# Attention and two expert layers: when the second batch's key heads are rounded, and x's second half ahead of a low part

### What is the reference?

```python
# attention: batch 2, heads 8, seq 576, head_dim 64, top_k 32
scores = scale * np.matmul(q, k.transpose(0, 1, 3, 2))
kth = np.partition(scores, -top_k, axis=-1)[..., -top_k:-top_k + 1]
scores = np.where(scores >= kth, scores, -1e9)
attn = np.exp(scores - max); attn = attn / (attn.sum + 1e-9)
out = np.matmul(attn, v)            # x: 1152 tokens x 512
# first layer pair, 512 -> 2048 -> 512
h = x @ w_in
g = np.maximum(h, 0.0) + alpha * np.minimum(h, 0.0)
x2 = g @ w_out
# then gates with noise, the best 2 of 8 experts for each token, and
# per expert: maximum(x2 @ w1[e], 0) @ w2[e], weighted and summed
```

### Which lines change?

The eight heads are rounded one to a tile, at the end of the tile in ScalarE's queue (tiles 23, 25 and 28 to 33) where five of them stood ahead of copy_scores. The low part is made after the product of the next tile (tiles 24, 26, 29 to 32 and 34), that of head 6 at the end of tile 33. On GpSimd both halves of x come ahead of low_g in every block with h == 1. On TensorE at tile 34 the transposes of h come ahead of the scores of tile 39.

```diff
--- before.py
+++ after.py
@@ -92,10 +92,9 @@
 Q_HIGH_AT, Q_LOW_AT = {0: 0, 4: 1}, {2: 0, 6: 1}
 
 
-K_HIGH_AT = {22: 0, 24: 1, 29: 2, 30: 4, 31: 6}
-K_HIGH_BEHIND = {29: 3, 30: 5, 31: 7}
-K_LOW_AT = {24: 0, 26: 1, 30: 2, 31: 4, 32: 6}
-K_LOW_BEHIND = {30: 3, 31: 5, 32: 7}
+K_HIGH_BEHIND = {23: 0, 25: 1, 28: 2, 29: 3, 30: 4, 31: 5, 32: 6, 33: 7}
+K_LOW_AT = {24: 0, 26: 1, 29: 2, 30: 3, 31: 4, 32: 5, 34: 7}
+K_LOW_BEHIND = {33: 6}
 
 
 W_HIGH_AT = {4: 0, 5: 1, 6: 2, 7: 3, 8: 4, 9: 5, 14: 6, 15: 7}
@@ -1116,6 +1115,9 @@
                     tile = HEADS * blk + h
                     if not (isinstance(tile, int) and tile == 0):
                         prob_transpose(tile, h, blk)
+                    late_scores = mixed_block and h == 2
+                    if late_scores:
+                        h_transpose(blk - 1, TURN_AT[h])
                     if not (last and h + AHEAD >= HEADS):
                         score_tile(tile + AHEAD, (h + AHEAD) % HEADS, blk + (h + AHEAD) // HEADS,
                                    1 if mixed_block and h + AHEAD >= HEADS else b)
@@ -1125,7 +1127,7 @@
                         h_transpose(blk - 2, REST_TURN_AT[h])
                     if mlp and h == 1:
                         x_transpose(blk - 1)
-                    if mlp and h in TURN_AT:
+                    if mlp and h in TURN_AT and not late_scores:
                         h_transpose(blk - 1, TURN_AT[h])
                     if h % 2 == 0 or h == 1:
                         prob_values(tile, h, blk, mixed_block, b)
@@ -1539,8 +1541,6 @@
                         high_g(blk - 2, REST_HIGH_AT[h])
                     if mlp and h in HIGH_AT:
                         high_g(blk - 1, HIGH_AT[h])
-                    if isinstance(tile, int) and tile in K_HIGH_AT:
-                        second_high_keys(K_HIGH_AT[tile])
                     if not first and not (last and h + AHEAD >= HEADS):
                         copy_scores(tile + AHEAD, h + AHEAD)
                     if h % 2 == 0 and not (last and h + 2 >= HEADS):
@@ -1828,26 +1828,21 @@
                     if isinstance(blk, int) and HEADS * blk + h in K_LOW_AT:
                         pool.wait_ge(pool_prob, HEADS * blk + h + 1)
                         low_keys(1, K_LOW_AT[HEADS * blk + h])
+                    if mlp and h == (1 if after_mixed else 0):
+
+                        normalise(blk - 1, 0)
+                    if mlp and h == 1 and blk > 1:
+                        normalise(blk - 1, 1)
                     if rest and h in REST_LOW_AT:
                         low_g(blk - 2, REST_LOW_AT[h])
                     if mlp and h in LOW_AT:
                         low_g(blk - 1, LOW_AT[h])
-                    if mlp and h == (1 if after_mixed else 0):
-
-                        normalise(blk - 1, 0)
-                    if mlp and h == 1 and blk > 1:
-                        normalise(blk - 1, 1)
                     if rest and h in REST_PRELU_AT:
                         prelu(blk - 2, REST_PRELU_AT[h])
                     if mlp and h in PRELU_AT:
                         prelu(blk - 1, PRELU_AT[h])
                     if isinstance(blk, int) and HEADS * blk + h in K_LOW_BEHIND:
-                        if h in LOW_AT:
-                            pool.wait_ge(pool_g_low, 4 * (blk - 1) + LOW_AT[h] + 1)
-                        elif h in PRELU_AT:
-                            pool.wait_ge(pool_g, 4 * (blk - 1) + PRELU_AT[h] + 1)
-                        else:
-                            pool.wait_ge(pool_g, 4 * (blk - 2) + REST_PRELU_AT[h] + 1)
+                        pool.wait_ge(pool_g_low, 4 * (blk - 2) + REST_LOW_AT[h] + 1)
                         low_keys(1, K_LOW_BEHIND[HEADS * blk + h])
                     if not last and h in Q_LOW_AT:
                         low_queries(blk + 1, Q_LOW_AT[h])
```

### What did one profiled run look like?

How to read it: one execution, slowest core, us unless ns; L and a number is a source line. 1 busy time by engine, 2 the same in 40 slices (tenths; PEclk the granted TensorE clock), 3 DMA queues, 4 the chain that set the end, 5 groups by cost and what they waited for, 6 DMA issues and landing times.

```text
span 722.2 us, 13742 instructions
## 1 busy us (share of the span) xinstructions
PE 660.5 (91%) x4688; PEld 563.1 (78%) x4688; DVE 528.7 (73%) x1111; ACT 466.6 (65%) x880; POOL 390.9 (54%) x436
## 2 busy tenths in 40 slices
PE   2468779999989999999999999899999999999994
PEld 2356657878867888888888788788998989989893
DVE  6999999989669989898998453785455554555520
ACT  6788877786887787787777645755354454544511
POOL 3598998878788677678767757121130311303112
PEclk9976999999999999999999999999999999999998
DMA  9889537545408535264472787745845828457222
GB/s 287 361 264 385 168 148 266 196 162 186 191 17 280 194 132 184 111 262 162 153 256 78 312 320 257 266 161 173 271 120 187 249 88 274 131 174 241 71 33 36
DMA packets 39964, 141.01 MB, mean 195 GB/s; under 512 B 11152, under 2 KB 12176, under 8 KB 35856
## 3 DMA queue, kind: packets, MB, share of 16 engines
q1 hardware_dynamic: 35520, 130.25, 50.2%
q0 software_dynamic: 4384, 9.98, 6.2%
HBM read 113.70 MB, written 45.73 MB: 221 GB/s over the span
## 4 chain that ended last, share of the span: by engine, by line
PE 70%; POOL 14%; ACT 6%; issue 4%; DVE 3%; DMA 2%; SPq 0%; POOLq 0%; ACTq 0%; DVEq 0%
PE bank L1275 11%; PE bank L1091 10%; PE ps_scores L1259 10%; PE bank L1054 7%; PE bank L1259 6%; PE bank L1030 6%; POOL expo L1778 4%; PE bank L1280 4%; PE bank L1059 3%; PE bank L1012 3%; PE ps_scores L981 3%; POOL w_in_parts L1790 2%; POOL k_parts L1735 2%; PE bank L1071 2%; PE bank L1294 1%
## 5 line engine op out<-in xcount | busy, mean ns | idle before, releaser
L443 DVE MAX8 top<-rest 128x8 f32<-128x576 f32 x216 | 152.3, 746 | 0.0
L1938 POOL DMA_INDIRECT out_dram<-ye,xe x24 | 42.8, 1784 | 189.9 <-ACT ye L1676 164.5
L1778 POOL TENSOR_TENSOR expo<-scores,expo 128x576 f32<-128x576 f32 x72 | 103.6, 1440 | 61.1 <-ACT scores L1368 61.0
L455 DVE MATCH_REPLACE8 rest<-top,rest 128x576 f32<-128x576 f32 x144 | 105.8, 742 | 0.0
L1091 PE MATMUL bank<-w_out_high,g_parts 128*128 128x512 f32 x288 | 99.6, 406 | 1.0 <-DVE g_parts L662 1.0
L669 DVE TENSOR_TENSOR w_lo<-raw,w_hi 128x1024 fp32r<-128x1024 f32 x64 | 78.0, 1225 | 20.0 <-ACT w_hi L1605 18.9
L1275 PE MATMUL bank<-w_hi,he_t 128*128 128x512 f32 x224 | 80.6, 401 | 0.0
L1030 PEld LDWEIGHTS bank<-v,prob_t 128*64 128x64 f32 (+1 forms) x1440 | 56.5, 143 | 28.8 <-ACT prob_t L1395 14.4
L1030 PE MATMUL bank<-v,prob_t 128*64 128x65 f32 (+1 forms) x1440 | 72.0, 239 | 4.6 <-ACT prob_t L1395 4.6
L1605 ACT CAST w_hi<-raw 128x1024 fp32r<-128x1024 f32 x64 | 66.7, 1045 | 6.7 <-DMA raw<-w_dram 6.5
L1259 PE MATMUL ps_scores<-xe_t,w_hi 128*128 128x320 f32 x320 | 70.9, 309 | 0.0
(11 more groups left out here) (242 smaller groups left out, 1622.6 us busy)
## 6 DMA issues: line engine op xcount, KB each, us to landing
raw<-w_dram SPq DMA_DIRECT2D x64, 512.0 KB, 9.7
w_in_parts<-w_parts_dram SPq DMA_DIRECT2D x14, 2048.0 KB, 7.9
x_sorted_dram<-x_sorted_dram SPq DMA_DIRECT2D x7, 2570.0 KB, 11.4
w_parts_dram<-w_in_parts SPq DMA_DIRECT2D x4, 2048.0 KB, 10.3
q_raw<-q_rows_dram SPq DMA_DIRECT2D x18, 256.0 KB, 4.9
w_in_raw<-w_in_dram SPq DMA_DIRECT2D x4, 1024.0 KB, 11.5
w_out_raw<-w_out_dram SPq DMA_DIRECT2D x4, 1024.0 KB, 14.2
w_lo<-w_parts_dram SPq DMA_DIRECT2D x2, 2048.0 KB, 13.1
```

What stands on the lines that cost most here:

```text
L443: nc.vector.max(dst, src).then_inc(chain if r < ROUNDS - 1 else dve_top, 1)
L455: nc.vector.match_replace(rest[:, k, :], top[:, (n + k) % 4, 8 * r:8 * r + 8], src, LOWEST).then_inc(chain, 1)
L1778: nc.gpsimd.tensor_tensor(expo[:, n % 4, :], scores[:, n % SBUFS, :], expo[:, n % 4, :], ALU.mult).then_inc(pool_prob, 1)
```

### How long did it take before?

| what | value |
|---|---|
| time, median of 3 runs | 728.9 us (727.87 to 730.03) |
| profiled execution, its time / its span | 723.99 / 722.2 us |
| TensorE busy in the span | 660.5 us, 91% |
| VectorE, ScalarE, GpSimd busy | 528.7, 466.6, 390.9 us |
| mean granted clock | 0.975 |
| one head rounded on ScalarE (L1375, L1376) | 0.68 and 0.67 us |
| low part of one head on GpSimd (L1735) | 1.32 us |
| half of x on GpSimd (L1797), low part of a chunk (L1814) | 0.61, 1.29 us |

### What happened to the run time?

The kernel needs nearly the same time, 0.33% less.

The change made the kernel faster, by less than forecast: 727.48 us median against 729.18 us for the kernel before (12 runs each), a ratio of 0.9967 with a 95% interval of 0.9952 to 0.9983, which is 2.4 us (1.2 to 3.5). Two later comparisons of the same pair gave 0.9926 (0.9906 to 0.9946) and 0.9940 (0.9919 to 0.9960). The profiled execution took 726.38 us, 2.4 us more than the profiled one of before, although the medians go the other way. Most of what follows is about that.

What follows compares the result with a forecast made beforehand. TensorE was taken to bound the attention stage, the rest following its end one for one. The terms 2.8 - 0.5 + 2.2 + 0.6 = 5.1 us off 728.9 gave 723.8 us, range 720.8 to 727.6.

Steps and rivals of the forecast that it cites:

- The keys' stretch: TensorE between 200 and 214 us: waits for tile 32's product, a scores buffer, h's copy and x go, 2.8 us won.
- TensorE's four waits: Tile 32's product 0.72 us, a scores buffer 0.28, the copy of h 1.39, x's second half 0.41; all expected to go.
- What is given back: Head 7's low part only after tile 34's product; TensorE may wait for h's copy at its new place, some 0.5 us.
- its strongest rival: Late low parts hold tiles 38 and 39, or head 2's rounding tile 29; clock dips again; about 731 us; slower 0.06.
- Tiles 17 and 25: TensorE's waits there for x (1.31, 0.97 us), then prob_t (0.60 us), mostly go: 2.2 of 2.9 us.
- The clock: Granted clock 0.55 for 3.8 us after tile 25's wait, costing about 1.7 us; a third counted as won, 0.6 us.
- the sum: Whole kernel: 2.8 - 0.5 + 2.2 + 0.6 = 5.1 us less, of 728.9 us.

### Why was the prediction right in direction and too large in size?

**The main cause.** The forecast was 5.1 us less; the first comparison measured 2.4. Moving the keys' rounding and x's halves takes waits away from TensorE, which the attention stage is bound by. At an equal clock the stretch from tile 15 to tile 35 falls from 118.12 us (119.53 less the 1.41 us by which tiles 25 to 27 are longer at the lower clock, 14.17 - 12.76) to 114.61 us, that is by 3.5 us. It repeats at the full clock: tiles 31 to 33 took 14.29 us before and 11.26, 11.27 and 11.26 us in three traces after. Behind tile 35 nothing changes: to tile 71 it is 194.4 us in all eight traces. The parts alone bear it out: with x's halves ahead of the chunk's low part as the only change 1.9 us came off at an equal clock (1.22 at tiles 15 to 18, 0.65 at 33 to 35), and with the new places of the keys and of h's transposes alone 1.9 us too (one fall of the clock in each trace). Together they bring less than 3.8 us, as the 0.65 us at tiles 33 to 35 does not add to the rest.

**The keys' stretch, counted as 2.8 us won.** Right that TensorE's four waits between 200 and 214 us (0.72, 0.28, 1.39 and 0.41 us) would all go. The first three are 2.39 us of idle time, but tiles 31 to 33 shorten by 3.03 us, and the keys alone do all of that (11.27 us). Without the fourth, tiles 33 to 35 take 11.78 us instead of 12.43 (x's halves alone). Together that is 3.68 us won.

**What is given back, counted as "some 0.5 us" at the transposes of h: this is the step that failed.** Tiles 33 to 35 took 13.71 us, 1.28 us more than before and 1.93 more than the 11.78 us without the wait for x. Of these, 0.35 us is the forecast wait for the copy of h at its new place (tile 34 to 35 takes 6.24 us instead of 5.89), so that much was right. The other 1.58 us (tile 33 to 34 takes 7.47 us instead of 5.89) the prediction put at nothing. There TensorE has a new wait of 1.52 us for prob_t of tile 33, the transposed probabilities: their transposes are ready, but ScalarE rounds head 6 (0.67 and 0.67 us) at the end of tile 32, just ahead of the copy. Putting that rounding behind the copies removed the wait and brought waits of 0.34 and 0.70 us at the next tile, so it won only 0.2 us. Net, the keys' stretch brings 1.75 us (3.68 - 1.93), where the prediction had 2.3. The waits that the prediction named as its strongest rival (late low parts of heads 6 and 7 hold the scores of tiles 38 and 39, or head 2's rounding holds tile 29) did not come: head 7's low part on GpSimd ends at 213.92 us and TensorE reaches the scores that need it at 214.45, and tiles 27 to 31, where head 2 is rounded, take 23.80 us as before. I had looked at what the late low parts on GpSimd hold up, and not at what the late rounding on ScalarE stands ahead of.

**Tiles 17 and 25, counted as 2.2 us.** Measured 1.74: 1.24 us at tiles 15 to 18, all of it from x's halves, and 0.50 us at tiles 25 to 27 (12.76 to 12.26). At tile 25 both parts are needed: with x's halves alone, x no longer stood behind a low part of 1.29 us, but the wait for prob_t grew from 0.60 to 1.26 us, since head 1 still stood ahead of it, and nothing was won. With the keys alone the wait for prob_t was gone and that for x grew from 0.97 to 1.49 us. Even with both, 0.22, 0.44 and 0.39 us of waits are left there.

**The clock, counted as 0.6 us.** Right that it was open, but no run bears out a gain. The fall was priced at 1.7 us and cost 1.41. In the first trace of before the granted clock is 0.55 from 163.7 to 167.5 us, right after waits of 0.97 and 0.60 us. In a second trace of the same kernel, behind the same two waits, it stays at 1.00 there and falls at 208 us instead, behind the waits at 202 to 206 us. Two traces after the change have no such fall between 107 and 440 us; a third has one at 212.5 us, behind the new wait of 1.52 us, and one beginning at 106.7 us, behind a wait of 2.71 us that the change does not touch, in all 2.9 us (1.34 + 1.56). The two levels are 2.4 and 1.2 GHz: the eight products of the first layer take 2.11 us at one and 3.61 us where it is mostly the other. The Trainium skill, "TensorE: Matmul & The Clock Gate", Part 1, says of the rise at the start that the activity window behind the clock is free-running, that it does not reset when a kernel starts, and that the point of change varies for that reason. These traces agree in so far as the same wait of 1.52 us was followed by the full clock twice and by the lower one once; the reason itself no run here shows. Both traces of before have one such fall and one trace of three after has two, so whether fewer waits make them rarer stays open, and none of them can be booked as won.

**From the trace to the measured time.** The steady gain is 3.5 us, 0.48% of 729.18, where the sum had 4.5 without the clock. The three comparisons of the same two kernels say 2.4, 5.4 and 4.4 us (0.33%, 0.74% and 0.60% of the median before). The first holds 3.5 us just at the end of its interval (1.2 to 3.5), the third well inside (2.9 to 5.9), the second not (3.9 to 6.9). The forecast of 5.1 us lies inside the last two, so the timed runs alone do not decide against it; the stretches of the traces do. How far one such comparison can be off without any change is seen from a copy of the kernel before, measured 0.9983 against itself, with an interval that leaves out 1. Where the timed runs of the first comparison lost the 1.1 us to 3.5 stays open, as they left no traces. The clock can be a part of it: the 12 runs after the change have a mean granted clock of 0.970 there, those of the later comparisons 0.972 and 0.973. Of 28 runs of the kernel before in one later comparison, the seven with a clock of 0.967 or less took 732.3 us on average and the eight with 0.975 or more 730.0, so a difference of 0.002 to 0.003 is worth about 0.4 to 0.7 us (an estimate from these averages).

**The profiled executions mislead.** The one after the change has a span of 724.6 us against 722.2 before, though its attention stage ends 4.5 us earlier. These 4.5 us are the steady 3.5 and the 1.4 of the fall of the clock in that trace of before, less 0.4 that were lost ahead of tile 15. The loss of the span seemed to stand between the last attention tile and the experts (57.65 against 51.54 us), and I first took it for a cost of the change, or for a stretch that varies widely. Neither held: a second trace of the unchanged kernel before has 56.24 us there, a span of 728.8 us, and ScalarE idle for 3.6 us there, as for 3.5 us after the change. Seven of eight traces lie at 56.2 to 57.7 us. The short one is the trace that stood as "before". It was also 4.9 us below its own kernel's median (723.99 against 728.9 us), which was there to be seen.

### What carries over to other kernels?

When a piece of work is moved in a queue, ask of each engine that does a part of it what now stands behind it: here GpSimd's part found room, and ScalarE's 1.35 us fell just ahead of a copy that TensorE needed. Compare profiled executions stretch by stretch between fixed instructions, not by their spans, and take a second trace of the unchanged kernel before a difference of a few microseconds is explained; if the profiled time lies well below the kernel's own median, begin there. For changes of under half a per cent, count the waits at an equal clock and keep falls of the clock out of the sum, as a scatter of 0.9 to 1.6 us each.

### What was not expected of the hardware?

- The attention stage repeats to 0.05 us over 36 tiles (194.39 to 194.44 us in eight traces of five programs). Nearly all scatter between executions is in three things: the work ahead of tile 15 (1.3 us between the eight traces), falls of the granted clock (0.9 to 1.6 us each), and the part behind the last tile (6.1 us to the experts, 2.1 us from there to the end).
- Behind the rounding of the experts' first weights ScalarE stands idle for 2.0 to 3.5 us ahead of a copy whose input is ready (the first layer's last product for it ends at about 440.9 us in the first trace after, the copy begins at 449.16). It does so in seven of eight traces of all the programs, and the eighth was 5 us faster in this stretch. The profile names no releaser. In the first trace after TensorE too stands idle for 1.57 us at 446.24 us, ahead of the last of twelve products of a chunk, between which the program has no wait. The Trainium skill, "Runtime: NRT & Kernel Launch", Instruction fetch mechanics, says that each engine's sequencer fetches its instructions by DMA, in blocks, while it executes the ones before. The DMA engines are busy at a share of 0.85 from 441 to 452 us in the first trace after, so late fetches are a candidate; but the short trace has 0.91 in the same stretch, and no run here shows that the idle time is a fetch. It was not tested.
